# Attention stage: k loaded once per batch, four buffers each for q and v, loads three tiles ahead

## The diff under test

Each batch's k is loaded once, as one run of 892 columns for six tiles (the first batch in three pieces, the others in two halves of the heads), into two buffers `kB`; q and v get four buffers each. All of them lie in the second slot of the weight ring. Loads of q and v for tile u+3 are issued at tile u, behind a wait for what last read their buffer. The loops over attention tiles on SyncE, GpSimd and TensorE are written out instead of looped. A placeholder keeps the buffers behind in their places.

```diff
-KW = (CPT - 1) * STEP + KEYS
+NT = S // P
+KL = (NT * CPT - 1) * STEP + KEYS
+KT = [0] + [(i * CPT - 1) * STEP + KEYS for i in (1, 3, NT)]
+NB = 4
...
+        sb("under_high_slot_0", [P, W], F32, sc)
+        kB = [sb(f"kB{i}", [P, HP, KL], F32, sc) for i in range(2)]
+        sb("under_low_slot_0", [P, 2 * W - 2 * HP * KL], F32, sc)
+        vS = [sb(f"vS{i}", [P, HP, 2, 2, VC], F32, sc) for i in range(NB)]
+        qs = [sb(f"qs{i}", [P, HP, CPT, CHUNK], F32, sc) for i in range(NB)]
...
-            def load_kq(u, j, first=False):
-                if not first:
-                    sp.wait_ge(scores, u - 1)
-                sp.dma_start(qs[j][:], qT[bass.ds(u, 1)]...).then_inc(ld_kq[j], 16)
-                sp.dma_start(kS[j][:], kW[bass.ds(u, 1)]...).then_inc(ld_kq[j], 16)
-            def load_v(u, j, first=False):
-                if not first:
-                    sp.wait_ge(pv, u - 1)
-                sp.dma_start(vS[j][:], vW[bass.ds(u, 1)]...).then_inc(ld_v[j], 16)
+            def load_q(u):
+                if u >= NB:
+                    sp.wait_ge(q_spread, 2 * (u - NB) + 2)
+                sp.dma_start(qs[u % NB][:], qT[u]).then_inc(ld_q[u % NB], 16)
+            def load_v(u):
+                if u >= NB:
+                    sp.wait_ge(pv, u - NB + 1)
+                sp.dma_start(vS[u % NB][:], vW[u]).then_inc(ld_v[u % NB], 16)
+            def load_k_first(piece):
+                at = slice(KT[piece], KT[piece + 1])
+                sp.dma_start(kB[0][:, :, at], kW[0, :, :, at]).then_inc(ld_k_first[piece], 16)
+            def load_k(b, half):
+                if b >= 2:
+                    sp.wait_ge(scores, NT * (b - 1))
+                at = slice(half * HP // 2, (half + 1) * HP // 2)
+                sp.dma_start(kB[b % 2][:, at], kW[b, :, at]).then_inc(ld_k[b % 2], 16)
...
-            load_kq(0, 0, True)
-            load_kq(1, 1, True)
-            load_v(0, 0, True)
-            load_v(1, 1, True)
+            load_q(0)
+            load_k_first(0)
+            load_q(1)
+            load_v(0)
+            load_k_first(1)
+            load_v(1)
             sp.dma_start(wg[:], wgn).then_inc(ld_const, 16)
+            load_q(2)
+            load_v(2)
+            load_k_first(2)
             sp.dma_start(noise_s, noise).then_inc(ld_const, 16)
-            load_kq(2, 0)
-            with sp.Fori(0, U // 2 - 2) as i:
-                for j in range(2):
-                    u = 2 * i + 1 + j
-                    load_kq(u + 2, (1 + j) % 2)
-                    load_v(u + 1, j)
-                    store_x(u - 1, j)
+            for u in range(U):
+                if u + 3 < U:
+                    load_q(u + 3)
+                    load_v(u + 3)
+                if u % NT in (1, 2) and u // NT + 1 < B:
+                    load_k(u // NT + 1, u % NT - 1)
+                if 1 <= u < U - 2:
+                    store_x(u - 1, (u - 1) % 2)
...
-            with pe.Fori(0, U // 2 - 2) as i:
-                for j in range(2):
-                    u = 2 * i + 2 + j
-                    score(u + 1, i + 1 + j, (1 + j) % 2)
-                    probs_t(u, j)
-                    xa_t(u - 1, (1 + j) % 2)
-                    gate(u - 2, j)
-                    pvs(u, i + 1, j)
+            for u in range(2, U):
+                if u + 1 < U:
+                    score(u + 1)
+                probs_t(u, u % 2)
+                xa_t(u - 1, (u - 1) % 2)
+                gate(u - 2, u % 2)
+                pvs(u)
```

More of the change, by code:

```diff
@@ L67, in ps @@
             return scope.enter_context(nc.psum_tensor(name, shape, F32))
+        sc = ExitStack()
+        sb("under_high_slot_0", [P, W], F32, sc)
[3 more added lines that the diff above has]
+        qs = [sb(f"qs{i}", [P, HP, CPT, CHUNK], F32, sc) for i in range(NB)]
+        sc.close()
         wH = sb("wH", [P, RING], F32R)
@@ L96, in build @@
         sc = ExitStack()
-        qs = [sb(f"qs{i}", [P, HP, CPT, CHUNK], F32, sc) for i in range(2)]
         qD = [sb(f"qD{i}", [P, HP, CPT, 2, CHUNK], F32, sc) for i in range(2)]
-        kS = [sb(f"kS{i}", [P, HP, KW], F32, sc) for i in range(2)]
-        vS = [sb(f"vS{i}", [P, HP, 2, 2, VC], F32, sc) for i in range(2)]
         pr = [sb(f"pr{i}", [P, H, KEYS], F32, sc) for i in range(2)]
@@ L107, in build @@
         rden = sb("rden", [P, H], F32, sc)
+        sb("one_hots", [P, 4480], F32, sc)
         iota_rm = sb("iota_rm", [P, SPREADS * RS, TOPK * U], BF16, sc)
@@ L204, in build @@
         const_dve = sem("const_dve")
-        ld_kq = [sem(f"ld_kq{i}") for i in range(2)]
-        ld_v = [sem(f"ld_v{i}") for i in range(2)]
+        ld_q = [sem(f"ld_q{i}") for i in range(NB)]
+        ld_k_first = [sem(f"ld_k_first{i}") for i in range(3)]
+        ld_k = [sem(f"ld_k{i}") for i in range(2)]
+        ld_v = [sem(f"ld_v{i}") for i in range(NB)]
         q_spread = sem("q_spread")
@@ L279, in _ @@
         def _(sp):
-            def load_kq(u, j, first=False):
-                if not first:
-                    sp.wait_ge(scores, u - 1)
-                sp.dma_start(qs[j][:], qT[bass.ds(u, 1)].rearrange("o p a b c -> (o p) a b c")).then_inc(ld_kq[j], 16)
-                sp.dma_start(kS[j][:], kW[bass.ds(u, 1)].rearrange("o p a b -> (o p) a b")).then_inc(ld_kq[j], 16)
-            def load_v(u, j, first=False):
-                if not first:
-                    sp.wait_ge(pv, u - 1)
-                sp.dma_start(vS[j][:], vW[bass.ds(u, 1)].rearrange("o p a b c d -> (o p) a b c d")).then_inc(ld_v[j], 16)
+            def load_q(u):
[14 more added lines that the diff above has]
+                sp.dma_start(kB[b % 2][:, at], kW[b, :, at]).then_inc(ld_k[b % 2], 16)
             def store_x(u, j):
@@ L351, in _, with spread @@
             pool.wait_ge(const_step, 4)
-            def spread(u, r, j, first=False):
-                pool.wait_ge(ld_kq[j], 32 * (r + 1))
-                if not first:
+            def spread(u):
+                j = u % 2
+                pool.wait_ge(ld_q[u % NB], 16 * (u // NB + 1))
+                if u >= 2:
                     pool.wait_ge(scores, u - 1)
@@ L359, in spread @@
                 for h in range(2):
-                    pool.tensor_scalar(qD[j][64 * h:64 * h + 64, :, :, h, :], qs[j][64 * h:64 * h + 64], 1.0, 0.0,
+                    pool.tensor_scalar(qD[j][64 * h:64 * h + 64, :, :, h, :], qs[u % NB][64 * h:64 * h + 64], 1.0, 0.0,
                                        ALU.mult, ALU.add).then_inc(q_spread, 1)
@@ L363, in spread @@
                     apart()
-            spread(0, 0, 0, True)
-            spread(1, 0, 1, True)
+            spread(0)
+            spread(1)
             pool.memset(upto[:], -1.0).then_inc(const_step, 1)
@@ L376, in _ @@
             pool.wait_ge(const_step, 11)
-            with pool.Fori(0, SPREADS) as i:
+            for i in range(SPREADS):
                 for j in range(2):
-                    spread(2 * i + 2 + j, i + 1, j)
+                    spread(2 * i + 2 + j)
                     wide, rows = ((iota_tm, TS), (iota_rm, RS))[j]
-                    pool.tensor_copy(wide[:, bass.ds(i * rows, rows), :],
-                                     numbers[:, bass.ds(i * rows, rows)].unsqueeze(2).to_broadcast([P, rows, TOPK * U])
+                    at = slice(i * rows, (i + 1) * rows)
+                    pool.tensor_copy(wide[:, at, :], numbers[:, at].unsqueeze(2).to_broadcast([P, rows, TOPK * U])
                                      ).then_inc(wide_iotas, 1)
@@ L944, in keep_warm, with score @@
                     tr(bank, ident[:], ident[:])
-            def score(u, r, j, first=False):
-                pe.wait_ge(ld_kq[j], 32 * (r + 1))
+            def score(u):
+                j, b, i = u % 2, u // NT, u % NT
+                if b == 0:
+                    pe.wait_ge(ld_k_first[0 if i == 0 else 1 if i < 3 else 2], 16)
+                else:
+                    pe.wait_ge(ld_k[b % 2], 32 * ((b + 1) // 2))
                 pe.wait_ge(q_spread, 2 * u + 2)
-                if not first:
+                if u >= 2:
                     pe.wait_ge(shifted, u - 1)
@@ L953, in score @@
                         c, g = divmod(k, 2)
+                        at = (i * CPT + k) * STEP
                         last = mm(S_ps[j][64 * c:64 * c + 64, 2 * hp + g, :], qD[j][:, hp, k],
-                                  kS[j][:, hp, k * STEP:k * STEP + KEYS],
+                                  kB[b % 2][:, hp, at:at + KEYS],
                                   start=True, stop=True)
@@ L966, in probs_t, with pvs @@
                 last.then_inc(probs_T, 1)
-            def pvs(u, r, j, first=False):
+            def pvs(u):
+                j = u % 2
                 pe.wait_ge(pD_low, u + 1)
                 pe.wait_ge(pD_high, u + 1)
-                pe.wait_ge(ld_v[j], 16 * (r + 1))
-                if not first:
+                pe.wait_ge(ld_v[u % NB], 16 * (u // NB + 1))
+                if u >= 1:
                     pe.wait_ge(normed, u)
```

(29 more changed lines are left out.)

## The computation

```python
# attention: chunks of 32 queries; each sees the 8 memory keys, 16 keys left of it, its own 32, 8 right of it
for c in range(nc):
    q_c = q[:, :, c_start:c_end]
    k_full = np.concatenate([mem_k, k[:, :, l_start:r_end]], axis=2)
    v_full = np.concatenate([mem_v, v[:, :, l_start:r_end]], axis=2)
    scores = scale * np.matmul(q_c, k_full.transpose(0, 1, 3, 2))
    a = softmax(scores)
    out[:, :, c_start:c_end] = np.matmul(a, v_full)
# experts: the two largest noisy logits of each token choose and weight two experts
noisy = x @ w_gate + np.log1p(np.exp(x @ w_noise)) * noise
out[mask] += weight * (np.maximum(x[mask] @ w1[e], 0.0) @ w2[e])
# last layer
h = np.maximum(np.maximum(x @ w1, x @ w2), x @ w3);  result = h @ w_out
```

## The kernel as it stood

| what | value |
|---|---|
| time, median of 3 runs | 1266.9 us (1266.87 to 1268.27) |
| span of the profiled execution | 1265.9 us |
| busy, TensorE matmul / VectorE / ScalarE / GpSimd | 96% / 27% / 28% / 27% |
| DMA, whole span | 123.35 MB, mean 97 GB/s |
| q loads, x stores | 24 each, 256.0 KB each |
| wait of GpSimd's spreading of q for the load of k, 20 to 130 us | 45.1 us in 20 waits |
| waits of SyncE's load of v for TensorE, 0 to 200 us | 31.9 us in 22 waits |
| instruction fetch (two queues) | 36 packets, 0.51 MB |

### One profiled run, no edit

How to read it: one execution, slowest core, us unless ns; L and a number is a source line. 1 busy time by engine, 2 the same in 40 slices (tenths; PEclk the granted TensorE clock), 3 DMA queues, 4 the chain that set the end, 5 groups by cost and what they waited for, 6 DMA issues and landing times.

```text
span 1265.9 us, 22835 instructions
## 1 busy us (share of the span) xinstructions
PE 1213.4 (96%) x7266; PEld 1016.6 (80%) x7267; DVE 341.8 (27%) x514; ACT 350.0 (28%) x482; POOL 344.5 (27%) x344
## 2 busy tenths in 40 slices
PE   7997399999999999999999999989999999999998
PEld 7886378888888888888888888878888888888887
DVE  5776821111111111111111111134441413232120
ACT  2333013334243342332433323321121111111111
POOL 4445415224152242340342513322120201110000
PEclk9998689999999999999999999989999999999999
DMA  8997215223233132241332413332111111110001
GB/s 273 312 322 238 97 34 182 101 70 106 82 116 108 50 124 83 68 147 41 108 108 75 138 53 107 101 99 70 50 50 50 43 57 34 51 36 24 25 1 67
DMA packets 44468, 123.35 MB, mean 97 GB/s; under 512 B 5808, under 2 KB 5936, under 8 KB 44400
## 3 DMA queue, kind: packets, MB, share of 16 engines
q1 hardware_dynamic: 28512, 80.10, 19.1%
q0 software_dynamic: 8240, 27.01, 7.8%
q10 hardware_dynamic: 7680, 15.73, 3.3%
HBM read 96.34 MB, written 28.31 MB: 98 GB/s over the span
## 4 chain that ended last, share of the span: by engine, by line
PE 91%; DVE 3%; DMA 2%; issue 1%; ACT 1%; POOL 1%; SPq 0%; ACTq 0%; POOLq 0%; DVEq 0%
PE A_ps L1049 8%; PE A_ps L1051 8%; PE A_ps L1050 8%; PE H_ps L1049 8%; PE Y_ps L1049 8%; PE Y_ps L1051 8%; PE H_ps L1051 8%; PE H_ps L1050 8%; PE Y_ps L1050 8%; PE HT_ps L1080 4%; DMA kS<-kW 2%; PE XG_ps L1058 2%; PE C_ps L1051 1%; PE C_ps L1050 1%; PE X_ps L1051 1%; PE X_ps L1050 1%
## 5 line engine op out<-in xcount | busy, mean ns | idle before, releaser
L390 POOL TENSOR_TENSOR wL<-raw,wH 128x1024 f32 (+1 forms) x72 | 171.6, 2401 | 249.8 <-ACT wH L568 247.9
L853 DVE TENSOR_TENSOR hTL<-HT_ps,hTH 128x1024 fp32r<-128x1024 f32 x55 | 67.4, 1225 | 566.6 <-ACT hTH L552 566.6
L1049 PE MATMUL A_ps<-x2TH,wH 128*128 128x512 f32 (+1 forms) x456 | 176.4, 387 | 1.4 <-DVE x2TL L879 1.4
L1051 PE MATMUL A_ps<-x2TH,wL 128*128 128x512 f32 (+1 forms) x456 | 174.3, 382 | 0.0
L1050 PE MATMUL A_ps<-x2TL,wH 128*128 128x512 f32 (+1 forms) x456 | 174.3, 382 | 0.0
L1049 PE MATMUL H_ps<-wH,xTH 128*128 x424 | 171.5, 404 | 1.4 <-issue 1.4
L1049 PE MATMUL Y_ps<-wH,hTH 128*128 x424 | 167.1, 394 | 2.6 <-DVE hTL L853 2.6
L1051 PE MATMUL Y_ps<-wH,hTL 128*128 x424 | 166.3, 392 | 0.0
L1051 PE MATMUL H_ps<-wH,xTL 128*128 x424 | 166.2, 392 | 0.0
L1050 PE MATMUL H_ps<-wL,xTH 128*128 x424 | 164.8, 389 | 0.0
L1050 PE MATMUL Y_ps<-wL,hTH 128*128 x424 | 164.6, 388 | 0.0
(11 more groups left out here) (185 smaller groups left out, 1466.9 us busy)
## 6 DMA issues: line engine op xcount, KB each, us to landing
raw<-weights SPq DMA_DIRECT2D x76, 512.0 KB, 3.5
y_rows<-ys ACTq DMA_DIRECT2D x53, 256.0 KB, 2.9
vS<-vW SPq DMA_DIRECT2D x24, 520.0 KB, 5.0
kS<-kW SPq DMA_DIRECT2D x24, 344.0 KB, 4.7
qs<-qT SPq DMA_DIRECT2D x24, 256.0 KB, 3.7
x_rows<-xa SPq DMA_DIRECT2D x24, 256.0 KB, 4.4
out<-raw SPq DMA_DIRECT2D x24, 256.0 KB, 2.0
y_rows<-x_rows ACTq DMA_DIRECT2D x1, 1792.0 KB, 8.8
```

Source lines behind the costliest of these rows:

```text
L390: pool.tensor_tensor(wL[:, bass.ds(at, CH)], raw[j][:], wH[:, bass.ds(at, CH)].bitcast(F32), ALU.subtract).then_inc(w_split, 1)
L853: dve.tensor_tensor(hTL[:], HT_ps[:], hTH[:].bitcast(F32), ALU.subtract).then_inc(hTL_ready, 1)
L1049: mm(out_, xH, wH_, start=first, stop=False)
L1051: return mm(out_, xL, wH_, start=False, stop=last)
```

## Forecast, written ahead of the run

Attention was taken as bound by DMA at 324 GB/s, with TensorE nearly level; 21 tiles of 4.2 us save 4.3 us, less about 0.9 us for first tile and joints, giving 1263.5 us, range 1259.0 to 1271.0.

## On the chip

New time over old: 0.9957, so close to no change.

| | before | after |
|---|---|---|
| time, median (runs) | 1267.59 us (4: 1266.87 to 1268.75) | 1263.12 us (4: 1262.21 to 1263.88) |
| ratio after / before, 95% interval | | 0.9957 (0.9943 to 0.9971) |
| span of the profiled execution | 1265.9 us | 1262.2 us |
| DMA, whole span | 123.35 MB | 122.40 MB |

The kernel is 4.5 us faster. First the kernel after the change in stretches of time; the columns are those of the earlier trace rows, which showed 14.15 us of TensorE in 15, a DMA share of 0.96 and 324 GB/s.

A forecast was written before the change was run, and what follows sets the result against it.

The forecast's parts named there:

- The smaller traffic: Attention loads: k falls from 344 to 297 KB a tile, the sum from 1,376 to 1,329 KB, 3.4% less.
- TensorE waits for transfers, by a little, before the change: Middle of attention: transfers end last by a little, tiles take 4.38 us, 4.17 us where no load holds one up.
- 324 GB/s as the rate of the DMA engines: Attention stage: DMA engines, 96% busy, were taken as nearly full at 324 GB/s, giving 4.20 us a tile after the change.
- TensorE's own tile as 4.17 us: Attention stage: a tile that no load holds up was read as taking 4.17 us (72.94 to 77.11).
- Deeper buffers take the loads off the start: Start of attention: tiles 2 to 5 were to take about 12.6 us instead of 13.61.
- The gain at the last tile: End of attention: 21 tiles of 4.2 us from 15.11 us end at 103.3 instead of 107.60, saving 4.3 us.
- Stores of x behind the k pieces, as the way to a slower kernel: Shared load/store queue: about 1 us stalls at eight places would end near 1271 us; slower had chance 0.17.
- About 0.9 us had been set aside: Attention: about 0.9 us taken back from the saving, for a non-ideal first tile and joints between batches.
- Fetching the written-out code: Unrolled attention loops: instruction fetch was named as also pointing to a slower kernel, without a size; slower had chance 0.17.
- What lies behind attention starts earlier by as much: Routing chain behind attention: starts earlier by the 4.3 us saved at the last tile; nothing else on the path changes.

## Looking back

### Why the prediction was right, and where its sum was not

The change made the kernel 4.5 us faster (1267.59 to 1263.12 us), and 1263.5 had been forecast (3.4 us under the 1266.9 on record before). The main cause of the gain is that q, v and k are loaded up to three tiles ahead into more buffers, so that TensorE no longer waits for its operands: with that part (and the written-out loops, which brought no gain by themselves), k loaded tile by tile with all of the old traffic, the kernel took 1259.89 us beside 1269.44, a ratio of 0.9922 (0.9906 to 0.9938). The smaller traffic is not the cause. As the change brings it, in two pieces of 892 KB, it works against the gain: with k once per batch but two buffers each for q and v the kernel took 1277.25 us, slower than before. Point by point:

- **TensorE waits for transfers, by a little, before the change: right. That the rate of the DMA engines sets the wait: not so.** Tiles started every 4.38 us. TensorE's score matmuls waited 5.6 us between 20 and 130 us for GpSimd's spreading of q, which itself waited for k to land. But each such load in the chain was issued only after SyncE had waited for a tile's normalized rows and issued their store; it then took 4.6 to 5.0 us to land. With the loads issued ahead of need, TensorE's waits for the spreading are gone.
- **324 GB/s as the rate of the DMA engines: wrong, and the step of the sum that failed.** From it, 3.4% less traffic was to bring a tile from 4.38 to 4.20 us, which is most of the gain forecast. The engines were 96% busy at 324 GB/s, but with more loads in the queue the same engines moved 404 GB/s (10 to 20 us, changed kernel), and 388 GB/s with k tile by tile (30 to 45 us). So the busy share did not tell a ceiling: 1,376 KB every 4.38 us are 322 GB/s, the rate that the tiles' own pace asked for. The traffic cut is worth nothing that shows: k once per batch in evenly spread pieces had a ratio of 0.9913 (0.9895 to 0.9931), and k tile by tile, with 3.5% more traffic, 0.9922.
- **TensorE's own tile as 4.17 us: too slow.** It had been read from two pieces of the chain, the second of which is cut short by 0.22 us. The timeline of the kernel before has 3.95 us for that step, and unstalled tiles after the change take 3.94 in the mean.
- **Deeper buffers take the loads off the start: right.** Tiles 2 to 5 were to take about 12.6 us instead of 13.61; by the timeline they took 12.76 (scores from 14.37 to 27.13 us).
- **The gain at the last tile: near, by luck.** Forecast were 21 tiles of 4.2 us, and last scores at 103.3 instead of 107.60 us; they came at 102.19. Measured were 87.5 us for the 21 tiles (14.68 to 102.19), where 21 times 3.94 are 82.7. The 4.8 us between are three steps held up by stores of x (0.7, 1.5 and 1.5 us over the mean) and one step of 0.9 us over it in which the granted clock was low (0.72 from 15 to 20 us). The rest is small.
- **Stores of x behind the k pieces, as the way to a slower kernel: the mechanism is there, the size was less.** Three stores took 7.9 to 8.8 us to land behind half a batch of k, and TensorE waited 3.3 us for normalized rows in all, not the 8 us of that forecast. About 0.9 us had been set aside for the first tile and for such joints. With the k pieces spread evenly these waits are gone and the kernel took 3.6 us less than the changed kernel on the same chip (1259.36 against 1262.96; the ranges of the runs, 1257.5 to 1262.3 and 1259.4 to 1266.1, overlap). Four buffers for the normalized rows took the waits away as well, but part of them moved to the loads of q, and that kernel took 1264.24 us beside 1269.44 (ratio 0.9952), no better than the change, in nine runs of which the five longest had a lower granted clock (a mean of 0.978 to 0.980 against 0.981 to 0.982).
- **Fetching the written-out code: no effect clear of the noise.** The kernel before with only its loops written out had a ratio of 1.0012 (0.9996 to 1.0027).
- **What lies behind attention starts earlier by as much: nearly.** Of 6.76 us at the last gate logits, 4.94 were left at the token table, because VectorE's routing steps fell otherwise against GpSimd's weight splits (twelve of 37 instructions changed in length, by 1.84 us in sum), and 4.30 at the first expert tile.

So the forecast named the right stage and direction, but gave most of the gain to the smaller traffic, and its time agreed because errors cancelled: a pace of 4.20 us a tile instead of 3.94 is 5.5 us too much over 21 tiles, and 4.8 us of stalls and low clock were not in it, for which 0.9 us had been set aside.

One part of the main cause is not taken apart. Every kernel with the gain also lets GpSimd spread q without waiting for k. Before, q was issued 0.5 us ahead of k and landed 3.8 us after its issue where k took 4.7, so the spreading could have started some 1.4 us earlier by an estimate, and TensorE's waits for it were at most 1.6 us each. Separate semaphores in the kernel before might thus have brought much of the gain with two buffers. No run shows it.

### What to carry to other kernels

A queue that looks 96% busy may still be short of work, as the one here at 324 GB/s was. Read a ceiling from the fastest stretch and not from the busiest share, and ask whether the rate is only traffic divided by the pace of the tiles. Take an engine's own pace from the timeline, from two steps in a row that nothing holds up; pieces of a chain are cut where they overlap. When loads are merged into fewer and larger ones, look at what shares the queue behind them: here a small store with a reader waiting paid for the large pieces in front (7.9 to 8.8 us instead of a median of 4.4), and the same bytes spread evenly, one piece to a tile, did without that price.

### What the runs showed of the hardware

- The DMA engines moved 404 GB/s over 10 us, nearly all of it loads, where 16 engines had been 94 to 96% busy at 315 to 324 GB/s in the kernel before (30 to 105 us). The Trainium skill, "DMA: Bandwidth & Descriptors", section "Specifications", gives about 358 GB/s as the limit of HBM for one core, which is half of the 716 of a stack that two cores share, and 435 for the fabric. The measurement, with one core at work, lies above the first and below the second, so the first is no limit here.
- TensorE's granted clock dipped while it was far from idle: in the changed kernel, at 0.72 of full speed from 15 to 20 us, after 2.86 busy us in the 5 us before. The levels are 1.2 and 2.4 GHz, so the stretch holds both. Scores that the chain shows with 0.93 to 1.20 us at the full clock took 1.71 us there, and 2.00 us in the kernel with two buffers after 4.02 us of standing. Windows of the changed kernel, columns as above:

```profile
10.00:15.00 5.00, 2.86 (x68) 2.51 (x66) 2.29 (x5) 2.65 (x4) 1.61 (x3) 0.93 1.05 393
15.00:20.00 5.00, 4.82 (x94) 4.49 (x92) 3.21 (x8) 1.94 (x4) 2.08 (x4) 0.72 1.05 415
```

- The same kernel reached its last tile at 102.19 us in one profiled execution and at 106.90 us in another, on another chip, with medians of 1263.12 and 1262.96 us. One trace of the attention stage is good for the mechanism, but for the size only to a few microseconds.
